# The sums of y for the seven-product scheme: one quarter of y kept unsplit, the sums dealt two a step, and their rounding one step later

## The edit

VectorE's 8 operations for each four sums become 7: quarter y12 (the first feature pair's second block of each half) is no longer split into high part and rest and added up again, but copied whole in fp32 out of PSUM into XWHOLE, which lies at the addresses of XT's high part. For the first two feature blocks `y_rounded` therefore makes two copies a chunk, one of the whole columns and one of the parted ones, and `y_rest` works on the parted columns alone. The sums are dealt two operations to each of the 14 steps n = 2 to 15 (before: three, three and two in steps of twelve). ScalarE rounds in step n what VectorE summed in step n - 1. The sums of the weights w1 and w2 (`pair_sums`, `pair_last` and their roundings) move by one step or two, and GpSimd's order follows.

```diff
@@ -68,7 +68,9 @@
         COEF = sb("COEF", [P, 6], F32)
         ABSB = sb("ABSB", [P, 2], F32)
         NEGA = sb("NEGA", [P, 4], F32)
-        XT = sb("XT", [P, 2, KT * T], F32R)
+        with ExitStack() as same:
+            XT = same.enter_context(nc.sbuf_tensor("XT", [P, 2, KT * T], F32R))[:, :, :]
+        XWHOLE = sb("XWHOLE", [P, 2, KT * T], F32)
 
         IL, IH, OL, OH = range(4)
         EARLY_W = 6
@@ -227,6 +229,7 @@
         g_lo = sem("g_lo")
         out_done = sem("out_done")
         y_hi = sem("y_hi")
+        y_whole = sem("y_whole")
         acc_free = sem("acc_free")
 
         ld_w4 = sem("ld_w4")
@@ -428,7 +431,9 @@
             def y_rounded(c):
                 act.wait_ge(out_done, (c + 1) * NF)
                 for m in range(KT):
-                    nc.scalar.copy(x_chunk(0, m, c), psum[:, 4 + m, :]).then_inc(y_hi, 1)
+                    if m < 2:
+                        nc.scalar.copy(XWHOLE[:, 0, m * T + c * CH:m * T + (c + 1) * CH][:, whole(c)], psum[:, 4 + m, whole(c)]).then_inc(y_whole, 1)
+                    nc.scalar.copy(x_chunk(0, m, c)[:, parted(c, m)], psum[:, 4 + m, parted(c, m)]).then_inc(y_hi, 1)
 
             def split_w4_hi(i):
                 act.wait_ge(ld_w4, 16)
@@ -488,7 +493,10 @@
             def y_rest(c):
                 for m in range(KT):
                     dve.wait_ge(y_hi, c * KT + (m + 1))
-                    nc.vector.tensor_tensor(x_chunk(1, m, c), psum[:, 4 + m, :], x_chunk(0, m, c).bitcast(F32),
+                    if m < 2:
+                        dve.wait_ge(y_whole, c * 2 + (m + 1))
+                    cols = parted(c, m)
+                    nc.vector.tensor_tensor(x_chunk(1, m, c)[:, cols], psum[:, 4 + m, cols], x_chunk(0, m, c)[:, cols].bitcast(F32),
                                             ALU.subtract).then_inc(acc_free, 1)
 
             for n in range(4, LAST):
@@ -607,14 +615,25 @@
 
             return psum[:, 4 - 4 * s:8 - 4 * s, 0:QT]
 
+        def y_whole_block(j, s):
+            at = j * T + (2 * s + 1) * QT
+            return XWHOLE[:, 0, at:at + QT]
+
         def y_block(e, k, s, half):
             at = k * T + (2 * s + half) * QT
             return XT[:, e, at:at + QT]
 
-        SUMS_BLOCK = 8
-        SUM_AT = (3, 5, 6, 8)
+        SUMS_BLOCK = 7
+        SUM_AT = (2, 4, 5, 7)
         LO_AT = (1, 2, 3, 4)
-        FOLD_SUMS = ((0,), (1, 2), (3,))
+
+        def whole(c):
+
+            return (slice(QT, CH), slice(0, 2 * P), slice(P, CH))[c]
+
+        def parted(c, m):
+
+            return slice(0, CH) if m >= 2 else (slice(0, QT), slice(2 * P, CH), slice(0, P))[c]
 
         def sum_place(s, j, i, e):
 
@@ -739,6 +758,13 @@
                 act.wait_ge(y_sum, SUMS_BLOCK * (2 * s + j) + SUM_AT[i])
                 nc.scalar.copy(sum_place(s, j, i, 0), YS[:, i, :]).then_inc(y_sum_hi, 1)
 
+            def sums_rounded(step):
+
+                for at in (2 * step, 2 * step + 1):
+                    q_, i = at // SUMS_BLOCK, at % SUMS_BLOCK
+                    if i + 1 in SUM_AT:
+                        sum_hi(q_ // 2, q_ % 2, SUM_AT.index(i + 1))
+
             def pair_hi(f):
 
                 act.wait_ge(w12_sum, 4 * f + 2)
@@ -790,16 +816,16 @@
                 round_w3(act, n)
                 if n % 2 == 0:
                     fold_hi(n // 2 - 1)
-                if n == 5:
+                if n == 6:
                     pair_hi(0)
-                if n == 8:
+                if n == 7:
                     sums_hi(0)
-                if n == 11:
+                if n == 10:
                     last_hi(0)
-                if n < 14:
-                    for i in FOLD_SUMS[(n - 2) % 3]:
-                        sum_hi((n - 2) // 6, (n - 2) // 3 % 2, i)
+                if n > 2:
+                    sums_rounded(n - 3)
             fold_hi(NF2 - 1)
+            sums_rounded(FOLDS - 3)
             for f in range(NF2):
                 middles(f, 0)
                 if f + 1 < NF2:
@@ -820,23 +846,44 @@
 
         def bilinear_vector(dve):
 
-            def recover(s, j, i):
+            def recover(s, j, to, k, half):
 
                 q_ = 2 * s + j
-                if q_ == 0 and i == 0:
+                if q_ == 0 and to == 0:
                     dve.wait_ge(y_hi, NCH * KT)
                     dve.wait_ge(acc_free, NCH * KT)
                 if q_ > 0:
                     dve.wait_ge(y_sum, SUMS_BLOCK * q_)
-                    dve.wait_ge(y_sum_lo, 4 * (q_ - 1) + LO_AT[i])
-                k, half = ((0, 0), (0, 1), (2, 1), (2, 0))[i]
-                nc.vector.tensor_tensor(YS[:, i, :], y_block(0, k + j, s, half).bitcast(F32), y_block(1, k + j, s, half).bitcast(F32),
+                    dve.wait_ge(y_sum_lo, 4 * (q_ - 1) + LO_AT[to])
+                nc.vector.tensor_tensor(YS[:, to, :], y_block(0, k + j, s, half).bitcast(F32), y_block(1, k + j, s, half).bitcast(F32),
                                         ALU.add).then_inc(y_sum, 1)
 
             def subtract(s, j, to, x, y, after):
 
                 dve.wait_ge(y_sum, SUMS_BLOCK * (2 * s + j) + after)
-                nc.vector.tensor_tensor(YS[:, to, :], YS[:, x, :], YS[:, y, :], ALU.subtract).then_inc(y_sum, 1)
+                nc.vector.tensor_tensor(YS[:, to, :], x, y, ALU.subtract).then_inc(y_sum, 1)
+
+            def sum_step(at):
+
+                s, j, i = at // SUMS_BLOCK // 2, at // SUMS_BLOCK % 2, at % SUMS_BLOCK
+                y12 = y_whole_block(j, s)
+                if i == 0:
+                    recover(s, j, 0, 0, 0)
+                elif i == 1:
+                    dve.wait_ge(y_whole, 2 * NCH)
+                    subtract(s, j, 0, y12, YS[:, 0, :], 1)
+                elif i == 2:
+                    recover(s, j, 2, 2, 1)
+                elif i == 3:
+                    if s + j > 0:
+                        dve.wait_ge(y_sum_lo, 4 * (2 * s + j - 1) + 2)
+                    subtract(s, j, 1, YS[:, 2, :], y12, 3)
+                elif i == 4:
+                    subtract(s, j, 2, YS[:, 2, :], YS[:, 0, :], 4)
+                elif i == 5:
+                    recover(s, j, 3, 2, 0)
+                else:
+                    subtract(s, j, 3, YS[:, 3, :], YS[:, 2, :], 6)
 
             def pair_sums(f):
 
@@ -890,22 +937,12 @@
                 w3_rest(dve, n)
                 if n % 2 == 0:
                     fold_rest(dve, n // 2 - 1)
-                if n == 4:
+                if n == 5:
                     pair_sums(0)
-                if n == 10:
+                if n == 9:
                     pair_last(0)
-                s, j, part = (n - 2) // 6, (n - 2) // 3 % 2, (n - 2) % 3
-                if n < 14 and part == 0:
-                    recover(s, j, 0)
-                    recover(s, j, 1)
-                    subtract(s, j, 0, 1, 0, 2)
-                if n < 14 and part == 1:
-                    recover(s, j, 2)
-                    subtract(s, j, 1, 2, 1, 4)
-                    subtract(s, j, 2, 2, 0, 5)
-                if n < 14 and part == 2:
-                    recover(s, j, 3)
-                    subtract(s, j, 3, 3, 2, 7)
+                sum_step(2 * (n - 2))
+                sum_step(2 * (n - 2) + 1)
             fold_rest(dve, NF2 - 1)
 
             for f in range(NF2):
@@ -959,15 +996,15 @@
                 pool.wait_ge(mid_added, 2 * n + 1)
                 nc.gpsimd.tensor_tensor(MID[:, 1, :], MID[:, 1, :], MID[:, 2, :], ALU.add).then_inc(mid_added, 1)
 
-            for n in range(2, 14):
-                for i in FOLD_SUMS[(n - 2) % 3]:
-                    sum_lo((n - 2) // 6, (n - 2) // 3 % 2, i)
-                if n == 5:
-                    pair_lo(0)
-                if n == 8:
-                    sums_lo(0)
-                if n == 11:
-                    last_lo(0)
+            for q_ in range(4):
+                for i in range(4):
+                    sum_lo(q_ // 2, q_ % 2, i)
+                    if q_ == 0 and i == 3:
+                        pair_lo(0)
+                    if q_ == 1 and i == 0:
+                        sums_lo(0)
+                    if q_ == 1 and i == 3:
+                        last_lo(0)
             for f in range(NF2):
                 add_middle(f, 0)
                 if f + 1 < NF2:
```

## The program it belongs to

```python
# _attn_ref: q, k, v of (2, 8, 768, 64), masked by cluster, softmax, times v -> x: (1536, 512)
y = g @ w_out                 # end of the first layer, (1536, 512); g from x @ w_in by a rational function
a = y @ w1                    # (1536, 512) x (512, 1024)
b = y @ w2
h = a * b @ w3                # (1536, 1024) x (1024, 1024)
return (h @ w_out2).astype(np.float32)   # (1024, 512)
```

## Where the time went without the edit

| | |
|---|---|
| median of 3 runs | 761.75 us (760.75 to 762.32) |
| profiled execution | 762.3 us; its span 760.5 us |
| granted TensorE clock, mean of the span | 0.993 |
| busy, share of the span | PE 96%, PEld 75%, DVE 66%, ACT 56%, POOL 47% |
| chain that ended last | PE 91%, DVE 3%, ACT 2%, DMA 1%, issue 1% |

### Profiler output for the unedited kernel

One profiled execution on the slowest core, in us unless ns is written; L12 is line 12 of the kernel. 1 busy time (PEld: TensorE's weight loads), 2 busy tenths in 40 slices (PEclk: granted clock), 3 DMA queues, 4 the chain that ended last, 5 costly groups with the idle time before them and its releaser, 6 DMA issues.

```text
span 760.5 us, 10217 instructions
## 1 busy us (share of the span) xinstructions
PE 732.7 (96%) x3633; PEld 571.9 (75%) x3633; DVE 500.6 (66%) x800; ACT 426.2 (56%) x728; POOL 359.3 (47%) x271
## 2 busy tenths in 40 slices
PE   4799999999999999999999999998889999999998
PEld 2566665666557688888888888876669999998886
DVE  6888888888855577677767776766664655544211
ACT  4366767667646888878666767754342233222222
POOL 4068687787885647642222224532444466551000
PEclk9899999999999999999999999999999999999999
DMA  7336565553411532000000032003000110000111
GB/s 156 66 89 163 139 155 131 119 124 94 116 42 35 150 122 66 1 1 0 1 1 1 1 110 111 1 28 111 28 28 5 53 29 28 28 0 15 56 43 55
DMA packets 62002, 47.59 MB, mean 63 GB/s; under 512 B 29856, under 2 KB 54272, under 8 KB 61952
## 3 DMA queue, kind: packets, MB, share of 16 engines
q1 hardware_dynamic: 61952, 46.94, 22.6%
HBM read 28.35 MB, written 3.15 MB: 41 GB/s over the span
## 4 chain that ended last, share of the span: by engine, by line
PE 91%; DVE 3%; ACT 2%; DMA 1%; issue 1%; SPq 0%; POOL 0%; DVEq 0%; ACTq 0%
PE psum L1090 89%; PE psum L1095 1%; DVE YS L833 1%; DVE YS L839 1%; DMA OPS<-OPS 1%; DVE psum L1601 1%; DVE WT L658 1%; DMA RAWQK<-in_k 1%; ACT WT L651 0%; ACT P L1384 0%; DVE MROW L1601 0%; PE psum L642 0%; ACT WC L735 0%; SPq L989 0%; PE psum L1168 0%
## 5 line engine op out<-in xcount | busy, mean ns | idle before, releaser
L1090 PEld LDWEIGHTS psum<-OPS 128*128 128x128 f32 x576 | 98.3, 193 | 52.4 <-issue 37.4
L1090 PE MATMUL psum<-OPS 128*128 128x384 f32 x576 | 129.6, 362 | 6.3 <-issue 2.3
L531 POOL TENSOR_TENSOR G<-TT,G 128x512 fp32r<-128x512 f32 x48 | 62.3, 1299 | 152.1 <-ACT G L421 152.1
L1762 POOL TENSOR_TENSOR PSUMS<-PSUMS,P 128x768 f32<-128x768 f32 x64 | 107.9, 1686 | 18.3 <-ACT P L1384 11.9
L1384 ACT ACTIVATE P<-psum 128x768 f32<-128x768 f32 x96 | 76.2, 808 | 47.4 <-PE psum L1090 46.1
L1601 DVE TENSOR_REDUCE psum<-psum 128x1 f32<-128x768 f32 x90 | 86.2, 957 | 23.4 <-PE psum L1090 23.4
L1090 PE MATMUL psum<-G,WSPLIT 128*128 128x512 f32 x360 | 86.6, 390 | 1.1 <-POOL G L531 1.1
L1090 PE MATMUL psum<-XT,WSPLIT 128*128 128x512 f32 x360 | 86.5, 389 | 0.0
L464 DVE SCALAR_TENSOR_TENSOR HH<-UU,ABSB,psum 128x512 f32<-128x512 f32 x48 | 35.9, 748 | 67.5 <-ACT TT L399 67.4
L1090 PEld LDWEIGHTS psum<-G,WSPLIT 128*128 128x128 f32 x360 | 67.4, 188 | 15.5 <-POOL G L531 1.5
L1090 PEld LDWEIGHTS psum<-XT,WSPLIT 128*128 128x128 f32 x360 | 67.6, 188 | 14.0
(11 more groups left out here) (123 smaller groups left out, 1236.1 us busy)
## 6 DMA issues: line engine op xcount, KB each, us to landing
OPS<-OPS SPq DMA_DIRECT2D x32, 192.0 KB, 3.0
W3R<-in_moe_w SPq DMA_DIRECT2D x8, 512.0 KB, 3.4
RAWF<-in_moe_w SPq DMA_DIRECT2D x16, 256.0 KB, 3.1
RAWQK<-in_q SPq DMA_DIRECT2D x16, 192.0 KB, 3.2
RAWQK<-in_k SPq DMA_DIRECT2D x16, 192.0 KB, 3.7
V<-in_v SPq DMA_DIRECT2D x16, 192.0 KB, 2.9
XT<-XH SPq DMA_DIRECT2D x32, 96.0 KB, 2.2
XT<-XL SPq DMA_DIRECT2D x32, 96.0 KB, 2.2
```

The source lines that it names most:

```text
L531: nc.gpsimd.tensor_tensor(G[:, n % 2, 1, :], TT[:, n % 4, :], G[:, n % 2, 0, :].bitcast(F32), ALU.subtract).then_inc(g_lo, 1)
L1090: return nc.tensor.matmul(o, stationary, moving, start=start, stop=stop, skip_group_check=True)
L1762: nc.gpsimd.tensor_tensor(total, P32[:, (2 * u) % 4, :, 0:HALF] if n == 1 else total, P32[:, (2 * u + n) % 4, :, 0:HALF], ALU.add).then_in ...
```

## Expected

TensorE was meant to bound the fold stage but waited for VectorE's rest of w3. Of 12.2 us above free pace, 1 us was left for late steps: gain 11.2 us, so 750.5 us, range 749.0 to 754.0 us.

## On the chip

Change in run time: -1.0%.

The kernel went from 761.85 us (760.75 to 762.32) to 753.93 us (753.38 to 754.39), a ratio of 0.9898 with a 95% interval of 0.9881 to 0.9915. The profiled execution took 754.39 us with a span of 752.6 us.

What follows compares the result with a forecast made beforehand.

Steps and rivals of the forecast that it cites:

- TensorE waits for w3: Fold stage: TensorE, meant to bound it, is held up by 7.9 us of named waits for VectorE's rest of w3.
- the stage: Fold stage, from fold 1 (the second) to the first of the seven products: 59.0 us before, 46.8 us forecast.
- the extra copies of y: ScalarE: about 0.4 us more a chunk, claimed to fall where it has idle time.
- the tie of ScalarE's queue to the sums: Fold stage: ScalarE idles 2.28 us for a sum before rounding w3, which VectorE awaits 1.06 us; rounding one step later removes this.
- some 2.2 us of VectorE against 3.20 us of TensorE: Fold stage: a step's remaining VectorE path (rounding, rest, two sums, WC rest every second step) against the distance of unwaited folds.
- single late steps: Fold stage: 1 us allowed for these, taken off the 12.2 us to be had.
- free pace: Fold stage without waits: 13 steps of 3.20 us and two folds without transposes of about 2.6, forecast as 46.8 us.
- Long GpSimd operations that stretch a sum by a microsecond fit into that slack: Fold stage: such stretching of VectorE's sums was claimed to fit between 2.2 us of VectorE and 3.20 us of TensorE.
- The sum: Fold stage: 59.0 us less 46.8 at free pace is 12.2 us, containing 7.9 of waits and 1.6 of lower clock.
- The way to the other side: Extra copies delay accumulator release and sums still collide with GpSimd's long operations: steps keep their length, 763.5 us; slower 0.03.

## Afterwards

### Why the prediction had the direction right and 3.4 us too much

The main cause of the gain: TensorE no longer waits so long for the rest of w3 that VectorE writes. Those waits fell from 7.9 to 1.5 us, the one fold that ran at a lower clock (4.58 us instead of 3.02) is gone, and the stretch from the second fold to the first of the seven products fell from 59.0 to 50.6 us, 8.5 us; the whole kernel fell by 7.9 us. The prediction was a gain of 11.2 us, to 750.5 us in a range of 749.0 to 754.0 us; the measured 753.93 us is at its upper edge.

**That TensorE waits for w3, and that this is what the change takes away: right**, by the waits above. That nothing behind the stage would move was right too: from the first product to the end both kernels leave 185.1 us.

**That the extra copies of y cost nothing: right.** A read by ScalarE 50 us ahead of the first of these copies starts 0.60 us later than before, and the second fold, behind all of them, starts 0.58 us later. The 0.6 us came in the start of the kernel, where the code is the same and the granted clock between 20 and 40 us was 0.71 instead of 0.83.

**That breaking the tie of ScalarE's queue to the sums is the cause: right in part only.** The kernel before with the deferred rounding alone took 762.2 us, no gain at all, although the tie was gone: VectorE's waits for the rounding of w3 between 512 and 572 us fell from 13.5 to 0.9 us. The changed kernel with the deferral undone took 757.4 us, so half of the gain needs it. The reason is that the tie had a use: as ScalarE rounded each sum at once, GpSimd subtracted while VectorE waited, and 28 of VectorE's 32 operations on the sums took 0.56 us or less. Deferred, they collide with the rests of the sums and many take 1.25 to 1.37 us; VectorE was busy 10.4 us longer in the stage with no instruction added. With zeros written in place of the rests of the sums, the kernel before with the deferral took 756.5 us. Fewer and evenly dealt sums are the other half: with eight operations instead of seven, dealt two and three to a step, and the deferral kept, the kernel took 756.6 us. The change also moved the sums of the weights by a step or two; what that alone is worth was not tried.

**The step that failed: a step has "some 2.2 us of VectorE against 3.20 us of TensorE", so only 1 us was left for single late steps.** The stage kept 3.4 us above a free pace of 47.15 us. I compared durations with the length of a step, but in every second step VectorE's work can't start with the step: it waits for the end of a fold and for ScalarE's rounding of WC, then makes the rest of WC, then the sums, and only behind them the rest of w3. In the last such step it took 3.8 us from the start of WC's rounding (560.86 us) to the start of the fold that waited (564.62 us), while the fold in between, started at 561.01 us, needs some 2.8 us (half of 5.55). Of the 3.4 us, 2.9 lie behind such steps. With the two sums put ahead of the rest of WC, nothing else changed, the stage fell to 48.65 us and the kernel to 751.9 us.

**"Long GpSimd operations that stretch a sum by a microsecond fit into that slack": wrong.** It is not only the long ones either. The two sums of a step, put at 1.1 us, took 1.83 us on average, and most of the excess arose beside GpSimd's rests of the sums, of 1.0 to 1.3 us. This is the other part of the same 3.4 us: with GpSimd writing zeros in place of the rests of the sums, the stage was 48.48 us and the kernel 751.3 us. Either remedy takes away 2 of the 3.4 us, since the chain has to be both in this order and stretched to be late. How the two add up was not tried. Of what either leaves, 1.5 and 1.3 us, most is one late fold behind sums that GpSimd's long rests of the weights stretched to between 1.6 and 2.7 us.

**The sum.** The last two folds and the lead into the product take 5.55 us, not the 5.2 of the sum, so 11.9 us were to be had and not 12.2. With 3.4 us kept, that is the stage's 8.5. Of the 3.4 us by which 750.5 us was missed, the late steps are 2.4 (3.4 instead of 1), these folds 0.35 and the later start of the stage 0.6. That both the miss and the lateness read 3.4 us is chance, and the measured time lies inside the range by no more than 0.1 us, through a margin that was not set aside for these late steps.

**The way to the other side** named the extra copies and the collisions. The copies did nothing. The collisions are real: with three sums in a step and no other relief they ate what the deferral gave, as the 762.2 us of the deferral alone show.

### What to carry to other kernels

Before a stage is called bound by one engine, follow the queue of each helper engine from the event that releases it, not from the start of the step, and put work that waits for nothing ahead of work that waits for the end of the step. Taking a wait away lets operations overlap that took turns before; look at which of them read SBUF on VectorE and GpSimd, and expect their durations, not only their places, to change. Two changes of which one alone gives nothing and the other half can give all together, so a part that shows no gain by itself is not shown to be useless.

### What was not expected of the hardware

VectorE's sum of two SBUF tiles of 128x384 took 0.55 us alone, up to 1.37 us when it began in the course of a subtraction of 1.0 to 1.3 us on GpSimd, and 2.74 us behind one of 2.41 us. Which of the two was stretched went by which began first. In the changed kernel a sum that began 0.11 us ahead of GpSimd's subtraction kept its 0.55 us, and the subtraction took 1.31 us instead of 1.00:

```profile
522.92 0.55 DVE L858 TENSOR_TENSOR YS<-XT 128x384 f32<-128x384 f32 x1
...
523.03 1.31 POOL L972 TENSOR_TENSOR TX<-YS,TX 128x384 fp32r<-128x384 f32 x1 [12.65 <-ACT TX L759]
```

VectorE's rest of w3, with one input in PSUM and one in SBUF, kept 0.68 to 0.69 us in all kernels, also beside GpSimd. The Trainium skill ("SBUF — State Buffer", section "Who interferes with whom") has the same division: outside the 2-port modes a VectorE instruction with at most one SBUF input does not contend with GpSimd. It gives no durations for such a sum. Here one that began at 562.08 us, behind GpSimd's subtraction of 561.93 to 562.95, ended at 563.36, 0.41 us after it, less than its 0.55 us alone.

Two windows of the kernel before show the clock (columns: window, length, PE busy and count, granted clock, DMA share, GB/s):

```profile
541.30:545.80 4.50, 4.50 (x13) 0.62 0.00 0
...
546.10:549.00 2.90, 2.90 (x15) 1.00 0.00 0
```

The fold behind the wait of 2.09 us ran for a part at 1.2 GHz (mean granted clock 0.62, 4.58 us), the next at 2.4 GHz (1.00, 3.02 us). Three late folds with the rounding deferred alone, two with GpSimd's subtractions of the sums and one without, show the same: behind waits of 1.98, 2.49 and 2.07 us they took 4.30, 4.60 and 4.59 us at a mean granted clock of 0.68, 0.61 and 0.62. Each of these waits cost 1.3 to 1.6 us more than itself. In the changed kernel no wait of this stage is longer than 0.61 us, and the granted clock of the stage is 1.00 instead of 0.97.
